# Attention, Fourier mixer and gated MLP in one kernel: every engine's calls in a new written-out order

## The chip, the cores and the metric

The kernel runs on one core of one Trainium2 chip. The metric is device time in microseconds (us). The kernel before takes 518.03 us (median of 3 runs, 517.77 to 520.39).

## The reference

Four batches of 1088 tokens with 128 features go through three stages. The kernel computes in float32, mostly by splitting an operand into a rounded high part and the rest, and adding products of the parts.

```python
# 1 attention with product features, per head of 32 features, 4 heads
phi(x) = outer(S1 @ x, S2 @ x).reshape(64)
kv = sum_s phi(k_s) v_s ;  z = sum_s phi(k_s)
x = (phi(q) @ kv) / (phi(q) @ z + 1e-6)
# 2 Fourier mixer and channel MLP
u = x + real(fft over tokens and features of x)
x = u + relu(((u - mean) / sqrt(var + 1e-6)) @ w1) @ w2
# 3 gated MLP with a product over tokens
h = relu(x @ w_in) ;  u, v = halves of h (512 each)
v = (v - mean) / sqrt(var + 1e-6)
out = (u * (W @ v + b)) @ w_out        # W is 1088 x 1088, over tokens
```

## The kernel before

A batch is held with features on the partitions and its 1088 tokens in three chunks of 384, 352 and 352 columns (`c` = 0, 1, 2). For the product over tokens W is held whole in two parts: `w_hi` and `w_lo` for the first eight blocks of 128 rows, and `w_ta` and `w_tb` for the last 64 rows and the bias. Each block arrives from memory in one of two stage buffers, ScalarE rounds it (`round_w`, L391), GpSimd subtracts to get the low part (`w_rest_of`, L294), and then the stage buffer takes the block after next (`load_w`, L234).

For batch `b` the work is, by helper:

- **front**: `keys`, `kv`, `query`, `numden`, divide, `fold`, `dft_over_d`, `dft_over_s`, `residual`, `center_u`, `variance`. It gives u and its statistics.
- **mlp**: per chunk four `up` and four `down` calls on TensorE, with `hidden` on ScalarE and `h1_rest` on VectorE between them, `u_round`/`u_rest` ahead and `add_mlp` behind.
- **v**: nine calls of `v_half` on TensorE (blocks of 128 tokens), each followed by a chain ScalarE `v_relu_of`, VectorE `v_stats`, ScalarE `v_std_of`, VectorE `v_norm` (L901), ScalarE `v_round_of`, GpSimd `v_rest` (L330). Three buffers of `vn` serve the chain.
- **spatial**: for each chunk `c` and each 128 of the 512 features (`d`) nine blocks `n`, three matmuls for each of the first eight and two for the last: 26 matmuls. For `c` = 0 block `n` needs `v_rest` of block `n`, and in batch 0 also block `n` of W.
- **gate and output**: `gate_u`, `gate` (L914), `project`, `out_copy`, store.

Each of the five engines has one queue and runs it in order; semaphores connect them. TensorE's order is in `start()` and `body(s)`. `start()` does the fronts of batches 0 and 1 and the mlp of batch 0. `body(s)` does v, spatial and output of batch `s`, the mlp of `s+1` beside chunk 0, and the front of `s+2` in the chunks 1 and 2. ScalarE, VectorE and GpSimd have a `start()` and a `body(s)` of their own in the same spirit. Within a body the pieces are placed by loops and fixed slices of the nine blocks. On GpSimd in body 0 the queue holds the low parts of W's last blocks between the `v_rest` calls, then the tail of W (L305) and the bias (L369).

All matmuls stand at one line (L1050), so the groups below are told apart by the names of the tiles: `front<-v_sb` is `kv`, `front<-ds_sb` is `dft_over_s`, `front<-early,w_nd` is `numden`, `front<-u_hi` is `up`, `spatial<-h_hi,wq_hi` is `query`, `spatial<-w_hi,v_hi` is `spatial`.

Of the kernel before, what the change touches and what calls it, by code (L numbers as in the profile page):

```python
# [5 lines left out]
F32 = mybir.dt.float32  # L6
# [29 lines left out]
def mixer_kernel(nc, qT, kT, vN, wk, wq, dft_s, cos_d, sin_d, center, w1, w2, w_in, wT, b_sp, w_out, out):  # L36
    ctx = ExitStack()
    with ctx:
# [32 lines left out]
        class Early:  # L71
# [64 lines left out]
        (ld_const, ld_raw, ld_cen, ld_wq, ld_tab, ld_wk, ld_k0, ld_k1, ld_v, ld_q0, ld_q1, ld_w0, ld_w1, ld_b, setup, w_rounded,  # L136
         w_rest, b_rounded, k_proj, kb_copied, phik_done, kv_done, nd_ready, qa_done, qb_done, qb_copied,
# [66 lines left out]
        def _(sp):  # L204
# [1334 lines left out]
```

## Time and profile before

| what | value |
|---|---|
| median of 3 runs | 518.03 us |
| the profiled execution's own time | 523.25 us |
| its span, first to last instruction | 521.5 us |
| TensorE busy | 470.4 us (90%) |
| VectorE busy | 234.2 us (45%) |
| ScalarE busy | 193.2 us (37%) |
| GpSimd busy | 109.7 us (21%) |
| mean granted clock of TensorE | 0.954 |

The profiled execution lasts 5.2 us longer than the median of the runs; 1.75 us of it lie outside its span. Busy shares are averages over stages that differ, so the span is read in stretches below. TensorE has two clock levels, 1.2 and 2.4 GHz; a granted clock of 0.9 in a stretch is a mix of the two.

### The profile page before, as it was taken

The page shows a single profiled execution, that of the slowest core. Times are in us where ns is not written, and L with a number is a line of the kernel's source. Part 1 is how long each engine was busy: PE and PEld are TensorE (multiplying, and loading weights), DVE is VectorE, ACT ScalarE, POOL GpSimd, SP SyncE. Part 2 cuts the span into 40 slices and gives each one's busy share as a digit, 9 for nine tenths or more (in the row PEclk, how much of TensorE's full clock was granted, in tenths as well). Part 3 has the DMA queues.
Part 4 walks back from the last instruction along what each step waited for, and adds up shares of the span by engine and source line. Part 5 has one row for each costly group of instructions (what it writes and reads, how often), then busy time and mean ns, then how long its engine had stood idle before and what let it go on. Part 6 is the DMA issues. An engine that isn't in the chain of part 4 may idle for free.

```text
span 521.5 us, 6532 instructions
## 1 busy us (share of the span) xinstructions
PE 470.4 (90%) x2486; PEld 423.5 (81%) x2486; DVE 234.2 (45%) x489; ACT 193.2 (37%) x410; POOL 109.7 (21%) x108
## 2 busy tenths in 40 slices
PE   4969677966789979999999979999999999999997
PEld 4858456845689868898998868898998999889996
DVE  2493578355755344146585344146585001652010
ACT  3562483343734143225454133225454111542011
POOL 3212055315554000002334000002334000340000
PEclk9979797878989989999999989999999999999999
DMA  7572012101400000000500000000000000000000
GB/s 211 159 204 86 1 44 83 47 0 43 131 1 1 16 0 0 15 0 2 144 0 1 16 0 0 15 1 2 15 0 1 15 2 14 15 3 15 1 14 15
DMA packets 16356, 17.35 MB, mean 33 GB/s; under 512 B 9727, under 2 KB 13763, under 8 KB 16325
## 3 DMA queue, kind: packets, MB, share of 16 engines
q1 hardware_dynamic: 16325, 16.93, 11.1%
q8 instruction: 20, 0.33, 0.2%
q14 instruction: 11, 0.09, 0.1%
HBM read 14.70 MB, written 2.23 MB: 32 GB/s over the span
## 4 chain that ended last, share of the span: by engine, by line
PE 78%; DVE 7%; ACT 5%; issue 4%; POOL 4%; DMA 1%; SPq 0%; ACTq 0%; POOLq 0%
PE spatial L1050 43%; PE hidden L1050 18%; PE front L1050 17%; POOL v_lo L335 2%; DMA stream<-qT 1%; DVE stream L852 1%; DVE stream L886 1%; DVE early L884 1%; DVE h_lo L874 1%; ACT h_hi L432 1%; POOL w_lo L299 1%; DVE stream L848 1%; ACT stream L454 1%; DVE early L802 1%; POOL v_tb L338 0%
## 5 line engine op out<-in xcount | busy, mean ns | idle before, releaser
L1050 PE MATMUL spatial<-w_hi,v_hi 128*128 128x352 f32 (+1 forms) x384 | 137.0, 357 | 12.0 <-POOL v_lo L335 12.0
L1050 PE MATMUL spatial<-w_hi,v_lo 128*128 128x352 f32 (+1 forms) x384 | 127.8, 333 | 0.0
L1050 PE MATMUL spatial<-w_lo,v_hi 128*128 128x352 f32 (+1 forms) x384 | 127.8, 333 | 0.0
L1050 PEld LDWEIGHTS spatial<-w_hi,v_hi 128*128 128x128 f32 x384 | 74.0, 193 | 18.8 <-issue 14.1
L1050 PEld LDWEIGHTS spatial<-w_lo,v_hi 128*128 128x128 f32 x384 | 74.4, 194 | 3.1 <-issue 0.6
L1050 PEld LDWEIGHTS spatial<-w_hi,v_lo 128*128 128x128 f32 x384 | 73.9, 192 | 0.0
L914 DVE TENSOR_TENSOR late<-spatial,late 128x352 f32<-128x352 f32 (+1 forms) x48 | 25.6, 534 | 94.9 <-ACT late L556 84.6
L335 POOL TENSOR_TENSOR v_lo<-vn,v_hi 128x512 fp32r<-128x512 f32 x32 | 41.6, 1302 | 97.4 <-ACT v_hi L547 97.1
L314 POOL TENSOR_TENSOR u_lo<-stream,u_hi 128x352 fp32r<-128x352 f32 (+1 forms) x12 | 11.6, 967 | 187.4 <-ACT u_hi L491 187.4
L556 ACT ACTIVATE late<-hidden 128x352 f32<-128x352 f32 (+1 forms) x40 | 18.8, 469 | 85.4 <-PE hidden L1050 85.1
L501 ACT ACTIVATE h_hi<-front 128x352 fp32r<-128x352 f32 (+1 forms) x48 | 22.5, 473 | 39.5 <-PE front L1050 38.9
L874 DVE SCALAR_TENSOR_TENSOR h_lo<-front,h_hi 128x352 fp32r<-128x352 f32 (+1 forms) x48 | 24.6, 533 | 25.6 <-ACT h_hi L501 25.6
L299 POOL TENSOR_TENSOR w_lo<-stage,w_hi 128x352 fp32r<-128x352 f32 (+1 forms) x24 | 24.5, 1049 | 44.6 <-ACT w_hi L395 44.6
L901 DVE TENSOR_SCALAR vn<-vn,mv,vr 128x512 f32<-128x512 f32 x36 | 31.8, 882 | 1.3
L893 DVE BATCH_NORM_STATS2 bst<-vn 128x6 f32<-128x512 f32 x36 | 24.8, 690 | 16.0 <-ACT vn L528 15.9
L1050 PE MATMUL hidden<-late,wo_sb 128*128 128x352 f32 (+1 forms) x96 | 31.2, 468 | 0.0
L1050 PEld LDWEIGHTS hidden<-late,wo_sb 128*128 128x128 f32 x96 | 17.9, 189 | 8.5
L528 ACT ACTIVATE vn<-hidden 128x512 f32<-128x512 f32 x32 | 19.0, 593 | 10.3 <-PE hidden L1050 10.3
L547 ACT ACTIVATE v_hi<-vn 128x512 fp32r<-128x512 f32 x32 | 20.0, 626 | 6.4 <-DVE vn L901 6.4
L1050 PE MATMUL hidden<-h_hi,w_hi 128*128 128x352 f32 (+1 forms) x48 | 17.8, 371 | 3.6 <-DVE stream L886 2.8
L442 ACT ACTIVATE vn<-spatial 128x352 f32<-128x352 f32 (+1 forms) x21 | 9.9, 472 | 29.1 <-PE spatial L1050 29.0
L563 ACT ACTIVATE late<-hidden 128x352 f32<-128x352 f32 (+1 forms) x12 | 5.6, 469 | 35.5 <-PE hidden L1050 35.5
(190 smaller groups left out, 858.7 us busy)
## 6 DMA issues: line engine op xcount, KB each, us to landing
stage<-wT SPq DMA_DIRECT2D x8, 544.0 KB, 3.5
stream<-qT SPq DMA_DIRECT2D x4, 544.0 KB, 5.9
v_sb<-vN SPq DMA_DIRECT2D x8, 256.0 KB, 4.4
early<-kT SPq DMA_DIRECT2D x3, 544.0 KB, 4.1
out<-late SPq DMA_DIRECT2D x8, 176.0 KB, 1.8
ds_sb<-dft_s SPq DMA_DIRECT2D x1, 1164.5 KB
out<-late SPq DMA_DIRECT2D x4, 192.0 KB, 1.9
early_next<-kT SPq DMA_DIRECT2D x1, 544.0 KB, 4.6
```

Of the source, the lines that this page charges most:

```text
L299: last = pool.tensor_tensor(w_lo[:, n, t0:t0 + tn], stage[n % 2][:, t0:t0 + tn], w_hi[:, n, t0:t0 + tn].bitcast(F32), ALU.subtract)
L314: pool.tensor_tensor(u_part[1][:, 0:tn], stream(b)[:, t0:t0 + tn], u_part[0][:, 0:tn].bitcast(F32), ALU.subtract).then_inc(u_split, 1)
L335: pool.tensor_tensor(v_lo[:, n, :], vn[:, i % 3, :], v_hi[:, n, :].bitcast(F32), ALU.subtract).then_inc(v_ready, 1)
L501: act.activation(h1_part[0][:, k % 2, 0:tn], hidden_bank(k)[:, 0:tn], ACT.Relu).then_inc(h1_rounded, 1)
L528: act.activation(vn[:, i % 3, :], v_bank(n)[:, :], ACT.Relu).then_inc(v_relu, 1)
L547: act.activation(dst, vn[:, i % 3, :], ACT.Copy).then_inc(v_rounded, 1)
L556: act.activation(u_sb[:, i % 2, 0:tn], gate_bank(c, d)[:, 0:tn], ACT.Relu).then_inc(u_relu, 1)
L874: nc.vector.scalar_tensor_tensor(out=h1_part[1][:, k % 2, 0:tn], in0=hidden_bank(k)[:, 0:tn], scalar=0.0, in1=h1_part[0][:, k % 2, 0:tn].b ...
L893: link(nc.vector.bn_stats(bst[:, i % 2, :], vn[:, i % 3, :]))
L901: nc.vector.tensor_scalar(vn[:, i % 3, :], vn[:, i % 3, :], mv[:, i % 2, 0:1], vr[:, i % 2, :], ALU.subtract, ALU.mult).then_inc(vn_done, 1)
L914: nc.vector.tensor_tensor(gT[:, d, 0:tn], s_bank(c, d)[:, 0:tn], u_sb[:, i % 2, 0:tn], ALU.mult).then_inc(gate_done, 1)
L1050: return nc.tensor.matmul(out, lhsT, rhs, start=start, stop=stop)
```

## The change

Three things are changed in the source.

1. Helpers that did several steps are split: `kv` and `query`'s companions by head pair, `dft_over_d` in three and `dft_over_s` in four parts, `project` in four, `residual` in two, `numden_copy` in `num_copy` and `den_copy`, `divide` in `den_invert` and `divide`, `w_rest_of` by column chunk. The matmuls and their operands are the same.
2. `start()` and `body(s)` are gone on every engine. Each engine's calls stand one below the other for the whole kernel, in a new order, the loads and stores of SyncE too.
3. The low part of W's last 64 rows and of the bias is computed on VectorE (`w_tail_rest`, `b_rest`), no longer on GpSimd, with a semaphore `w_tail` of its own. ScalarE's table for the square root is asked for just ahead of the first `deviation` and not at the very start.

```diff
-            def w_rest_of(n):
+            def w_rest_of(n, c):
+                t0, tn = CHUNKS[c]
                 pool.wait_ge(w_rounded, n + 1)
-                if n < NT - 1:
-                    for t0, tn in CHUNKS:
-                        last = pool.tensor_tensor(w_lo[:, n, t0:t0 + tn], stage[n % 2][:, t0:t0 + tn],
-                                                  w_hi[:, n, t0:t0 + tn].bitcast(F32), ALU.subtract)
-                    last.then_inc(w_rest, 1)
-                else:
-                    pool.wait_ge(w_rest, n)
-                    for t0, tn in CHUNKS:
-                        last = pool.tensor_tensor(w_ta[TAIL:P, t0:t0 + tn], stage[n % 2][TAIL:P, t0:t0 + tn],
-                                                  w_ta[TAIL:P, t0:t0 + tn].bitcast(F32), ALU.subtract)
-                    last.then_inc(w_rest, 1)
+                pool.tensor_tensor(w_lo[:, n, t0:t0 + tn], stage[n % 2][:, t0:t0 + tn],
+                                   w_hi[:, n, t0:t0 + tn].bitcast(F32), ALU.subtract).then_inc(w_rest, 1)
...
+            def w_tail_rest():
+                dve.wait_ge(w_rounded, NT)
+                nc.vector.tensor_tensor(w_ta[TAIL:P, :], stage[(NT - 1) % 2][TAIL:P, :],
+                                        w_ta[TAIL:P, :].bitcast(F32), ALU.subtract).then_inc(w_tail, 1)
+            def b_rest():
+                dve.wait_ge(b_rounded, 2)
+                nc.vector.tensor_tensor(w_tb[BONE:BONE + 1, :], b_row[BONE:BONE + 1, :],
+                                        w_tb[BONE:BONE + 1, :].bitcast(F32), ALU.subtract).then_inc(w_tail, 1)
...
+            def first_table():
+                act.wait_ge(setup, 5)
+                act.activation(vr[:, 0, :], eps[:], ACT.Sqrt)
```

TensorE in the front of batch 0. In the kernel before, `spatial<-v_sb` is `kv` of batch 1, `front<-ds_sb` the transform over the tokens of batch 0, `spatial<-q_next` a `query` of batch 1 and `front<-stream_57,cen_sb` the first `center_u` of batch 0:

```order
L1050 MATMUL spatial<-v_sb,early_next 128x128 x18
L1050 MATMUL front<-ds_sb,early 128x273 x6
L1050 MATMUL spatial<-q_next_91,wq_hi 128x384
L1050 MATMUL spatial<-q_next_91,wq_lo 128x384
L1050 MATMUL spatial<-q_next_91,wq_hi 128x384
L1050 MATMUL spatial<-q_next_91,wq_lo 128x384
L1050 MATMUL front<-ds_sb,early 128x273 x6
L1050 MATMUL spatial<-q_next_91,wq_hi 128x384
L1050 MATMUL spatial<-q_next_91,wq_lo 128x384
L1050 MATMUL spatial<-q_next_91,wq_hi 128x384
L1050 MATMUL spatial<-q_next_91,wq_lo 128x384
L1050 MATMUL front<-stream_57,cen_sb 128x384
```

After the change the same rows of the queue, from the first `query` of batch 1 on:

```order
L1545 MATMUL spatial<-q_next_91,wq_hi 128x384
L1545 MATMUL spatial<-q_next_91,wq_lo 128x384
L1545 MATMUL spatial<-q_next_91,wq_hi 128x384
L1545 MATMUL spatial<-q_next_91,wq_lo 128x384
L1545 MATMUL front<-ds_sb,early 128x273 x12
L1545 MATMUL spatial<-v_sb,early_next 128x128 x18
L1545 MATMUL front<-stream_57,cen_sb 128x384
L1545 MATMUL spatial<-q_next_91,wq_hi 128x384
L1545 MATMUL spatial<-q_next_91,wq_lo 128x384
L1545 MATMUL spatial<-q_next_91,wq_hi 128x384
L1545 MATMUL spatial<-q_next_91,wq_lo 128x384
L1545 MATMUL front<-stream_57,cen_sb 128x352 x2
```

The twelve matmuls of `dft_over_s` now stand together ahead of the eighteen of `kv(1)`, and the three `center_u` follow closely, with only one `query` between them.

ScalarE in body 1, the front of batch 3 before the change. `vn<-spatial` is the copy for a `query`, `early<-front` and `stream_58<-front` are the four copies behind `numden(3, 0)`, `h_hi<-stream_58` the rounding of q for chunk 2, `late<-hidden` a `gate_u`:

```order
L442 ACTIVATE vn<-spatial 128x352
L451 ACTIVATE early<-front 64x384
L452 ACTIVATE early<-front 64x384
L453 ACTIVATE stream_58<-front 64x384
L454 ACTIVATE stream_58<-front 64x384
L432 ACTIVATE h_hi<-stream_58 64x352 x2
L442 ACTIVATE vn<-spatial 128x352 x2
L556 ACTIVATE late<-hidden 128x352
```

The same place after the change, from the rounding of q for chunk 2 on:

```order
L514 ACTIVATE h_hi<-stream_58 64x352 x2
L644 ACTIVATE late<-hidden 128x352
L523 ACTIVATE vn<-spatial 128x384
L644 ACTIVATE late<-hidden 128x352
L523 ACTIVATE vn<-spatial 128x352 x2
L539 ACTIVATE stream_58<-front 64x384
L540 ACTIVATE stream_58<-front 64x384
L523 ACTIVATE vn<-spatial 128x352
L531 ACTIVATE early<-front 64x384
L532 ACTIVATE early<-front 64x384
```

The rounding of q for chunk 2 and the copies of both `query` calls of chunk 1 now stand ahead of the copies behind `numden(3, 0)`.

GpSimd in body 0 before the change. `v_lo<-vn` is `v_rest`, `w_lo<-stage` a piece of `w_rest_of`, `w_ta` and `w_tb` the tail of W and the bias, `u_lo` a `u_rest`:

```order
L335 TENSOR_TENSOR v_lo<-vn,v_hi 128x512
L299 TENSOR_TENSOR w_lo<-stage_89,w_hi 128x384
L299 TENSOR_TENSOR w_lo<-stage_89,w_hi 128x352 x2
L335 TENSOR_TENSOR v_lo<-vn,v_hi 128x512 x2
L299 TENSOR_TENSOR w_lo<-stage_90,w_hi 128x384
L299 TENSOR_TENSOR w_lo<-stage_90,w_hi 128x352 x2
L335 TENSOR_TENSOR v_lo<-vn,v_hi 128x512
L314 TENSOR_TENSOR u_lo<-stream_58,u_hi 128x352
L305 TENSOR_TENSOR w_ta<-stage_89,w_ta 64x384
L305 TENSOR_TENSOR w_ta<-stage_89,w_ta 64x352 x2
L335 TENSOR_TENSOR v_lo<-vn,v_hi 128x512 x2
L314 TENSOR_TENSOR u_lo<-stream_58,u_hi 128x352
```

The same place after the change:

```order
L377 TENSOR_TENSOR v_lo<-vn,v_hi 128x512
L348 TENSOR_TENSOR w_lo<-stage_89,w_hi 128x384
L348 TENSOR_TENSOR w_lo<-stage_89,w_hi 128x352
L377 TENSOR_TENSOR v_lo<-vn,v_hi 128x512 x2
L348 TENSOR_TENSOR w_lo<-stage_89,w_hi 128x352
L348 TENSOR_TENSOR w_lo<-stage_90,w_hi 128x384
L348 TENSOR_TENSOR w_lo<-stage_90,w_hi 128x352
L377 TENSOR_TENSOR v_lo<-vn,v_hi 128x512
L356 TENSOR_TENSOR u_lo<-stream_58,u_hi 128x352
L348 TENSOR_TENSOR w_lo<-stage_90,w_hi 128x352
L377 TENSOR_TENSOR v_lo<-vn,v_hi 128x512
L356 TENSOR_TENSOR u_lo<-stream_58,u_hi 128x352
```

The tail and the bias are gone from this queue, and the pieces of W's blocks 6 and 7 are spread between the `v_rest` calls.

## Rows read from the trace of the kernel before

**Rows 1.** The page, its line of busy engines.

```profile
PE 470.4 (90%) x2486; PEld 423.5 (81%) x2486; DVE 234.2 (45%) x489; ACT 193.2 (37%) x410; POOL 109.7 (21%) x108
```

**Rows 2.** Windows: width; busy us (instructions) of PE, PEld, DVE, ACT, POOL; clock, DMA share, GB/s.

```profile
0.00:34.60 34.60, 22.54 (x110) 18.91 (x110) 17.12 (x37) 16.86 (x36) 8.78 (x16) 0.99 0.75 210
34.60:64.80 30.20, 26.17 (x114) 20.75 (x114) 15.53 (x29) 12.05 (x23) 7.17 (x7) 0.79 0.13 44
64.80:110.90 46.10, 34.41 (x151) 28.00 (x152) 30.92 (x66) 24.38 (x51) 19.65 (x20) 0.87 0.15 49
110.90:167.90 57.00, 46.99 (x225) 43.27 (x226) 30.23 (x61) 27.70 (x56) 27.33 (x24) 0.90 0.15 40
167.90:243.30 75.40, 71.56 (x397) 64.35 (x396) 29.25 (x65) 22.45 (x49) 0.12 (x1) 0.95 0.02 6
243.30:286.40 43.10, 41.86 (x230) 39.06 (x228) 28.28 (x59) 21.73 (x50) 17.49 (x16) 1.00 0.16 44
286.40:360.70 74.30, 70.47 (x396) 63.37 (x396) 29.01 (x65) 22.49 (x49) 0.17 (x1) 0.98 0.02 6
360.70:445.90 85.20, 83.98 (x472) 79.04 (x472) 32.96 (x69) 26.79 (x61) 17.46 (x16) 1.00 0.02 7
445.90:521.50 75.60, 72.42 (x401) 66.71 (x399) 20.92 (x46) 18.78 (x40) 11.58 (x9) 1.00 0.03 11
```

**Rows 3.** Waits of TensorE over the span: total us, times, longest.

```profile
PE spatial L1050 <- POOL v_lo L335: 12.0, 6, 4.1
...
PE spatial L1050 <- DVE early L802: 6.8, 2, 3.4
...
PE front L1050 <- DVE stream L852: 5.0, 3, 1.8
```

**Rows 4.** Timeline of TensorE, 34 to 66 us: start, duration, operation, idle before.

```profile
39.86 5.10 PE L1050 MATMUL spatial<-v_sb,early_next 128*128 128x128 f32 x36
...
44.88 3.03 PE L1050 MATMUL front<-ds_sb,early 91*128 91x273 f32 x12
...
64.84 0.41 PE L1050 MATMUL front<-u_hi,w_hi 128*128 128x384 f32 x1 [0.78 <-issue]
```

**Rows 5.** Timeline of VectorE at 33 us: a fold subtraction over 543 columns.

```profile
33.85 0.72 DVE L825 TENSOR_TENSOR early<-stream 128x543 f32<-128x543 f32 x1
```

**Rows 6.** Timeline of TensorE around its hole in body 1.

```profile
310.69 0.63 PE L1050 MATMUL spatial<-h_hi,wq_hi 128*128 128x352 f32 x1 [3.39 <-DVE early L802]
...
311.12 0.49 PE L1050 MATMUL spatial<-h_hi,wq_lo 128*128 128x352 f32 x1
...
316.16 0.32 PE L1050 MATMUL spatial<-h_hi,wq_hi 128*128 128x352 f32 x1
```

**Rows 7.** Timeline of ScalarE just ahead of that hole.

```profile
305.89 0.49 ACT L451 ACTIVATE early<-front 64x384 f32<-64x384 f32 x1 [2.11 <-PE front L1050]
...
308.92 0.46 ACT L442 ACTIVATE vn<-spatial 128x352 f32<-128x352 f32 x1
```

**Rows 8.** Timeline of VectorE, two normalisations: GpSimd quiet, GpSimd in w_lo.

```profile
108.23 0.55 DVE L901 TENSOR_SCALAR vn<-vn,mv,vr 128x512 f32<-128x512 f32 x1
...
117.98 1.31 DVE L901 TENSOR_SCALAR vn<-vn,mv,vr 128x512 f32<-128x512 f32 x1
```

**Rows 9.** Groups by line and timeline of GpSimd: the tail of W and bias.

```profile
L305 POOL TENSOR_TENSOR w_ta<-stage,w_ta 64x352 fp32r<-64x352 f32 (+1 forms) x3 | 3.0, 1035 | 1.6 <-issue 1.6
...
151.57 2.53 POOL L369 TENSOR_TENSOR w_tb<-stage,w_tb 1x1088 fp32r<-1x1088 f32 x1
```

**Rows 10.** Groups (busy us, mean ns) and DMA issues (KB, us to landing): a W block.

```profile
L299 POOL TENSOR_TENSOR w_lo<-stage,w_hi 128x352 fp32r<-128x352 f32 (+1 forms) x24 | 24.5, 1049 | 44.6 <-ACT w_hi L395 44.6
...
L395 ACT ACTIVATE w_hi<-stage 128x1088 fp32r<-128x1088 f32 x8 | 8.9, 1107 | 0.3 <-DMA stage<-wT 0.3
...
stage<-wT SPq DMA_DIRECT2D x8, 544.0 KB, 3.5
```

**Rows 11.** Timeline of ScalarE at the start: the table load.

```profile
0.74 1.28 ACT L726 ACT_TABLE_LOAD   x1 [0.74 <-PEq L1532]
```

More of the change, by code:

```diff
@@ L372, in _ @@
[L372 to L387 removed]
+            v_rest(0, 1)
@@ L803, in features_q, with den_invert @@
                                         ALU.mult).then_inc(phiq_done, 1)
+            def den_invert(b, c):
+                dve.wait_ge(den_copied, b * NC + c + 1)
+                link(invert(early(b).rden[:, c, 0:CHUNKS[c][1]], CHUNKS[c][1]))
             def divide(b, c):
@@ L1043, in _ @@
-            start()
-            for s in range(B):
-                body(s)
+            q_rest(0, 0, 0)
+            features_k(0, 0)
+            q_rest(0, 0, 1)
+            q_rest(0, 1, 0)
+            q_rest(0, 1, 1)
+            features_k(0, 1)
+            q_rest(0, 2, 0)
+            q_rest(0, 2, 1)
+            features_q(0, 0, 0)
+            features_q(0, 0, 1)
+            weights_nd(0)
+            features_q(0, 1, 0)
+            features_q(0, 1, 1)
+            den_invert(0, 0)
@@ new lines, in _ @@
+            den_invert(1, 1)
+            add_mlp(0, 0)
+            divide(1, 1)
+            den_invert(1, 2)
+            h1_rest(0, 1, 0)
+            divide(1, 2)
+            h1_rest(0, 1, 1)
+            fold(1)
+            inverse(0, 1)
+            h1_rest(0, 1, 2)
+            h1_rest(0, 1, 3)
+            add_mlp(0, 1)
+            h1_rest(0, 2, 0)
+            h1_rest(0, 2, 1)
+            v_stats(0, 0)
+            cos_sin(1, 0)
+            v_norm(0, 0)
+            h1_rest(0, 2, 2)
@@ new lines, in _ @@
+            q_rest(2, 1, 1)
+            q_rest(2, 2, 0)
+            features_q(2, 1, 0)
+            gate(0, 1, 1)
+            features_q(2, 1, 1)
+            q_rest(2, 2, 1)
+            features_q(2, 2, 0)
+            features_q(2, 2, 1)
+            gate(0, 1, 2)
+            den_invert(2, 0)
+            den_invert(2, 1)
+            den_invert(2, 2)
+            divide(2, 0)
+            divide(2, 1)
+            divide(2, 2)
+            fold(2)
+            gate(0, 1, 3)
+            cos_sin(2, 0)
@@ new lines, in _ @@
+            query(1, 0, 0)
+            dft_over_s(0, 0, 1)
+            dft_over_s(0, 0, 0)
+            dft_over_s(0, 1, 1)
+            dft_over_s(0, 1, 0)
+            kv(1, 0)
+            kv(1, 1)
+            center_u(0, 0)
+            query(1, 0, 1)
+            center_u(0, 1)
+            center_u(0, 2)
+            query(1, 1, 0)
+            up(0, 0, 0)
+            variance(0, 0)
+            query(1, 1, 1)
+            numden(1, 0)
+            up(0, 0, 1)
+            variance(0, 1)
```

2101 lines of the change are left out of this document (1467 added, 634 removed).

## The prediction

> **What bounds the kernel now.** I read the page first, then the busy time by stretch, then who TensorE waited for, then its timeline at the holes. The page says 90% busy for TensorE and 45% for the next engine [rows 1]. So TensorE's work sets a floor, and what a new order can give back is TensorE's idle time (521.5 - 470.4 = 51.1 us) and the matmuls that run at the low clock behind a hole. The stretches [rows 2] show where this is. I name them A to I in their order.
>
> - A (0 to 34.6, first loads, front of batch 0 up to its fold): idle 12.1 us.
> - B (to 64.8, the transform of batch 0 and the start of front 1): idle 4.0, granted clock 0.79.
> - C (to 110.9, mlp of batch 0 beside front 1): idle 11.7, clock 0.87.
> - D (to 167.9, body 0 up to its chunk 0): idle 10.0, clock 0.90.
> - E and G (the rest of bodies 0 and 1): idle 3.8 each.
> - F (the stretch of body 1 that answers to D): idle 1.2, clock 1.00.
> - H and I (to the end): idle 1.2 and 3.2.
>
> D and F do almost the same matmuls, 225 and 230 of them, and D takes 57.0 us where F takes 43.1. That pair is the best measure of what waiting costs here. In none of the stretches is VectorE over 67% busy (30.92 of 46.1 in C), ScalarE over 53% or GpSimd over 48%. The waits are therefore latency: chains over four engines with too little other work between two links. The longest kinds are `spatial` for `v_rest` (12.0 us), `query` for the features (6.8 us) and `center_u` for the residual (5.0 us) [rows 3].
>
> **The change, part by part.** No matmul is added or removed, so the sum is over idle and slow time. It is made against the profiled execution, 523.25 us.
>
> *A, costed at 0.* The chain of front 0 has the same calls on VectorE and ScalarE up to the fold. The rounding of wq now stands behind the copies of `keys(0)` on ScalarE, and `divide` is split so that `den_invert` can start before the numerator copy. These pull in opposite directions; as an estimate from the piece sizes (a GpSimd subtraction of 1.05 us [rows 10], a ScalarE copy of 0.46 us [rows 7]) I bound it by 1.5 us to either side.
>
> *B, gain 7.* `kv(1)` takes TensorE from 39.86 for 5.10 us, and the first `dft_over_s(0)` starts only behind it at 44.88 [rows 4]. In the new queue it stands ahead of `kv(1)`, with one `query` before it, so the transform can start about 4 us earlier, and `kv(1)` fills the time in which VectorE makes the residual. Then the old queue has `numden(1, 0)`, two `variance` and two `query` between the first `center_u` and the first `up` at 64.84, each with a wait of its own. In the new one `up(0, 0, 0)` comes behind the three `center_u` and two `query`. That is another 3 us after deducting the TensorE work that it jumps over. Ends: 4 (the first step alone) and 10.
>
> *C, gain 7.6.* Floor 34.4 us (TensorE's own busy time, part of it slow), now 46.1. VectorE has 30.9 us to do here and that in one queue, so I do not expect the floor. I take 38.5, where VectorE would be 80% busy. Ends: 0 and 11.7.
>
> *D, gain 11.* F's 43.1 us is what the same calls take when they are fed. Body 0 has W's last blocks, its tail and the bias besides. On GpSimd the tail and bias cost 3.0 + 2.53 = 5.5 us [rows 9] in the queue that the 12.0 us of waits point to. They go to VectorE. Two subtractions over 1088 columns there are 2 x 1088/543 x 0.72 = 2.9 us [rows 5], and they stand late, behind the last `v_norm`, where `spatial` of block 8 alone needs them. The pieces of W's blocks 6 and 7 are spread between `v_rest` calls, so that at most two (2.1 us) stand ahead of one instead of three. And the mlp of batch 1 is interleaved with `spatial`. I take 43.1 + 2.9 = 46.0. Ends: 5 and 13.9.
>
> What this move costs in the other direction shows in `v_norm`. It takes 0.55 us with GpSimd quiet and 1.31 us while GpSimd is in `w_lo` [rows 8]. The Trainium skill (SBUF — State Buffer, section Who interferes with whom) says that VectorE and GpSimd share a port pair as an exclusive lock, and that a VectorE operation with two SBUF inputs blocks against a GpSimd one that reads SBUF. The trace agrees in direction, a lengthening of 0.76 us. By that rule each of the two moved subtractions may wait for or hold up one GpSimd call, and the gain of D would be about 2 us smaller.
>
> *E and G, gain 5 each.* The hole in body 1 is 3.39 us long, and the matmuls behind it last 0.49 and not 0.32 us [rows 6]. About ten of them are slow before the clock is back; at up to 0.17 each, less their overlap, I take 1.3 us more. ScalarE has the four copies behind `numden` from 305.89 and the rounding of q for chunk 2, and only then at 308.92 the copy that `query` needs [rows 7]. In the new queue the rounding and both copies stand ahead of these four. Body 0 has the same hole. 3.39 + 1.3 + 0.4 for the short wait behind = 5. Ends: 2 (a part comes back at another link) and 5.5.
>
> *F, H, I.* Gain 1 for F's wait for `v_tb`, 0.5 for H and I together. I's idle time is mostly the last gate, copy and store, which stand as before.
>
> *The table load.* It is one more instruction of 1.28 us [rows 11] ahead of the first `deviation`, in C, where ScalarE idles 21.7 us. I cost it at 0; without this cover it costs 1.3. By the Trainium skill (ScalarE: Activation LUTs, section What ACT_TABLE_LOAD costs) a switch of set takes about 2.66 us with its drain; by that the uncovered price would be twice as high.
>
> *New waits.* Queues are in order, and orders this fine have many links. I deduct one hole of the size known here, 3.4 us.
>
> Sum: 7 + 7.6 + 11 + 5 + 1 + 5 + 0.5 - 3.4 = 33.7. The profiled execution would take 489.5 us. The profiled execution before lies 5.2 us over the median, so the median is forecast at **484 us**. With every upper end (10 + 11.7 + 13.9 + 5.5 + 1 + 5.5 + 1.5 + 1.5, no new wait) the gain is 50.6 us, a median of 467; with every lower end (4 + 0 + 5 + 2 + 0 + 2 + 0 - 1.5 - 3.4) it is 8, a median of 510.
>
> **The rivals.**
>
> 1. *Start-up stays chain-bound.* B gains 4, C 2, D 5, the bodies 11, minus 1: 21 us, median 497. For it: in C two three-deep engine chains (hidden and h1; copies, invert, divide) share VectorE's one queue at 67% already. Against: each engine idles a third of C and more.
> 2. *Nearly every hole closes.* 47 us, median 471. For it: F shows a fed stretch at 97% busy and clock 1.00. Against: VectorE would have to be 90% busy in C.
> 3. *Slower: W's loads in ScalarE's queue.* A `round_w` placed too early parks ScalarE until GpSimd has freed the stage buffer and the block has landed: 3.15 + 3.5 + 1.1 = 7.8 us [rows 10]. Everything of front 1 and mlp 0 stands behind it. If this happened for all six blocks from 2 to 7 it would cost 46.8 us against the 37.1 gained, with the new hole 3.4: 13.1 us slower than before, median 531. It decides from the fifth block parked on. Against it: W has 8 blocks x 3.15 = 25 us of GpSimd work spread over 100 us, and ScalarE waited only 0.3 us for W's loads so far [rows 10].
> 4. *The gain is handed back.* The buffers are the same (three `vn`, two stage buffers, two banks for `spatial`), and each new early start may meet a full buffer later. Then the time stays at 518. Against: E and G's hole comes from ScalarE's order alone.
>
> **How the numbers follow.** Forecast 0.58, rival 1 0.20, rival 2 0.11, rival 3 0.07, rival 4 0.04. The forecast's own range is 477 to 492. The range over all takes in rivals 1 and 2: 468 to 503. Within 0.5% (2.6 us, about what a measurement of this kernel can tell from no change) is rival 4; slower is rival 3; the rest is faster: 0.89, 0.04, 0.07.
>
> **What would show it.** B: `dft_over_s(0)` starts near 41 and the first `up` near 56 to 58. C: the first `spatial` near 96. D: `keys(2)` near 142. E and G: no wait of `query` over 1 us, granted clock 1.00. On VectorE `w_tail_rest` and `b_rest` near 1.45 us each. TensorE's busy time falls below 460 us, since fewer matmuls are slow, and its idle time is about 25 us. The forecast is wrong if C or D keep idle times near 10 us (rival 1), or if ScalarE shows waits for the W loads of over 3 us (rival 3).

## The result and the profile after

| | before | after |
|---|---|---|
| median, us (range, runs) | 518.1 (517.77 to 520.39, 4) | 471.12 (470.98 to 471.59, 4) |
| span of the profiled execution, us | 521.5 | 469.3 |
| TensorE busy, us | 470.4 | 449.2 |
| TensorE idle, us | 51.1 | 20.1 |

The ratio is 0.909, with a 95% interval of 0.906 to 0.911. The kernel is 47 us faster. The forecast was 34 us. The time is the one that rival 2 gave (471), and it lies inside the range of 468 to 503.

The page of the kernel after answers to [rows 1]. The lines are busy time by engine, the granted clock in 40 slices, and the shares of the chain that ended last:

```profile
PE 449.2 (96%) x2486; PEld 408.8 (87%) x2486; DVE 224.3 (48%) x491; ACT 191.2 (41%) x411; POOL 103.1 (22%) x104
...
PEclk9998999999999999999999999999999999999999
...
PE 92%; ACT 3%; DVE 2%; DMA 1%; issue 1%; POOL 1%; SPq 0%; ACTq 0%; POOLq 0%
```

The matmul records are the same 2486, but TensorE is busy for 21.2 us less. Most of this is matmuls that ran at the low clock before. A smaller part comes from the waits: a 352-column matmul is recorded with 0.32 us but the next one starts 0.16 us behind it, so one that stands ahead of a wait counts 0.16 us more, and there are 21 such waits fewer (33 and 12); as an estimate that is 3 to 5 us. The other 31.0 us of the 52.2 between the two spans are idle time. Whoever counts idle time alone sees three fifths of the gain.

To say where it came from, both traces are best cut at points that mean the same in both. TensorE's first `spatial` matmul of a body and its first one of chunk 1 (352 columns) are such points. Ahead of the first `spatial` the queue held 252 matmul instructions before and holds 258 now. Ahead of the first one of chunk 1 it holds 462 in both. In body 1 the cuts stand at 802 and 1008 before and at 801 and 1006 now. The kernel before, cut at these points in bodies 0 and 1 (columns as in [rows 2]):

```profile
0.00:110.93 110.93, 83.12 (x375) 67.70 (x376) 63.60 (x130) 53.32 (x108) 35.59 (x43) 0.88 0.33 98
110.93:166.29 55.36, 45.38 (x214) 41.63 (x215) 29.33 (x59) 26.14 (x53) 26.08 (x22) 0.90 0.16 41
166.29:245.97 79.68, 75.84 (x416) 67.75 (x416) 32.65 (x74) 25.42 (x57) 3.49 (x5) 0.96 0.02 5
245.97:284.76 38.79, 37.55 (x209) 35.63 (x208) 24.81 (x50) 19.02 (x44) 15.37 (x14) 1.00 0.18 49
284.76:521.50 236.74, 228.52 (x1277) 210.76 (x1276) 83.83 (x180) 69.33 (x152) 29.21 (x25) 0.99 0.02 8
```

The kernel after at the same points:

```profile
0.00:94.27 94.27, 77.19 (x385) 63.13 (x385) 60.70 (x130) 56.25 (x111) 32.43 (x41) 0.98 0.38 115
94.27:130.80 36.53, 36.53 (x208) 35.56 (x206) 27.71 (x58) 22.87 (x47) 20.69 (x19) 1.00 0.23 63
130.80:203.56 72.76, 72.60 (x413) 64.97 (x413) 33.21 (x75) 27.85 (x63) 6.38 (x7) 1.00 0.10 29
203.56:240.27 36.71, 36.71 (x210) 35.62 (x208) 22.08 (x52) 16.41 (x37) 12.25 (x11) 1.00 0.02 6
240.27:469.30 229.03, 226.21 (x1279) 209.55 (x1278) 80.60 (x179) 67.85 (x154) 31.33 (x28) 1.00 0.02 8
```

I call the five stretches start-up, body 0 chunk 0, body 0 rest, body 1 chunk 0, and end. They give 16.7 + 18.8 + 6.9 + 2.1 + 7.7 = 52.2 us. The largest piece is body 0's chunk 0. It was idle for 10.0 us and clocked at 0.90, and now it is busy from its first to its last us at 1.00. A part of this piece only changed its place. Six matmul instructions that stood behind the first `spatial` stand ahead of it now: a `center_u` and two `variance` of batch 1, and three of a `v_half`. An unrounded float32 matmul passes its columns twice. So counted, chunk 0 held 82,752 columns before and holds 79,040 now, and at the rate of the new stretch (36.53 us for 79,040) the difference is about 1.7 us. As a measure of the order, 18.8 is 1.7 too high and the start-up's 16.7 is 1.7 too low.

Who TensorE still waits for in the kernel after (total us, times, longest), against [rows 3]:

```profile
PE front L1545 <- DMA early<-kT: 5.6, 1, 5.6
PE front L1545 <- DVE early L1140: 2.5, 1, 2.5
PE spatial L1545 <- POOL wq_lo L342: 2.2, 1, 2.2
PE front L1545 <- ACT stream L540: 2.1, 1, 2.1
PE front L1545 <- DVE h_lo L1198: 2.0, 2, 1.5
PE hidden L1545 <- ACT early L569: 1.2, 2, 0.9
```

All three kinds of [rows 3] have left the head of the list: there is no wait for `v_rest`, none of a `query` for the features, and `center_u` waits once, for 1.2 us, where it waited 5.0. Of the 20.1 us that are still idle, 17.1 lie ahead of the first `spatial` and 12.3 of these in the first 35 us, where batch 0's front has nothing beside it.

### The profile page after: what moved, and what is told of

It is laid out like the page before. It is cut to its first block, busy times and chain, and to the rows that moved or that the text cites. A ratio compares the mean times of both kernels' runs of the same rounds, so it can differ in the third digit from the quotient of the medians.

```text
span 469.3 us, 6542 instructions
## 1 busy us (share of the span) xinstructions
PE 449.2 (96%) x2486; PEld 408.8 (87%) x2486; DVE 224.3 (48%) x491; ACT 191.2 (41%) x411; POOL 103.1 (22%) x104
## 4 chain that ended last, share of the span: by engine, by line
PE 92%; ACT 3%; DVE 2%; DMA 1%; issue 1%; POOL 1%; SPq 0%; ACTq 0%; POOLq 0%
PE spatial L1545 50%; PE front L1545 21%; PE hidden L1545 21%; DMA early<-kT 1%; DVE turned L1062 0%; ACT early L569 0%; ACT early_next L532 0%; ACT early_next L531 0%; POOL v_lo L377 0%; ACT L670 0%; POOL wq_lo L342 0%; DVE early_next L1064 0%; ACT w_hi L478 0%; DVE h_lo L1198 0%; ACT q_next L514 0%
## 5 line engine op out<-in xcount | busy, mean ns | idle before, releaser
L1545 PE MATMUL spatial<-w_hi,v_hi 128*128 128x352 f32 (+1 forms) x384 | 132.0, 344 | 0.0
L1545 PE MATMUL spatial<-w_hi,v_lo 128*128 128x352 f32 (+1 forms) x384 | 125.6, 327 | 0.0
L1545 PE MATMUL spatial<-w_lo,v_hi 128*128 128x352 f32 (+1 forms) x384 | 125.4, 327 | 0.0
L1545 PEld LDWEIGHTS spatial<-w_hi,v_hi 128*128 128x128 f32 x384 | 72.1, 188 | 3.8 <-POOL v_lo L377 0.2
L1545 PEld LDWEIGHTS spatial<-w_lo,v_hi 128*128 128x128 f32 x384 | 72.3, 188 | 3.4
L644 ACT ACTIVATE late<-hidden 128x352 f32<-128x352 f32 (+1 forms) x40 | 18.7, 468 | 96.5 <-PE hidden L1545 56.4
L365 POOL TENSOR_TENSOR x_lo<-stream,x_hi 128x352 fp32r<-128x352 f32 (+1 forms) x12 | 11.6, 970 | 151.7 <-ACT x_hi L601 104.7
L1198 DVE SCALAR_TENSOR_TENSOR h_lo<-front,h_hi 128x352 fp32r<-128x352 f32 (+1 forms) x48 | 24.9, 526 | 19.1 <-ACT h_hi L588 18.8
L1545 PE MATMUL hidden<-late,wo_sb 128*128 128x352 f32 (+1 forms) x96 | 33.5, 471 | 0.0
L1225 DVE TENSOR_SCALAR vn<-vn,mv,vr 128x512 f32<-128x512 f32 x36 | 24.9, 691 | 1.3
L1545 PE MATMUL front<-u_hi,w_hi 128*128 128x352 f32 (+1 forms) x48 | 17.2, 359 | 2.2 <-DVE h_lo L1198 2.0
```

Of the source, the lines that this page charges most:

```text
L644: act.activation(u_sb[:, i % 2, 0:tn], gate_bank(c, d)[:, 0:tn], ACT.Relu).then_inc(u_relu, 1)
L1198: nc.vector.scalar_tensor_tensor(out=h1_part[1][:, k % 2, 0:tn], in0=hidden_bank(k)[:, 0:tn], scalar=0.0, in1=h1_part[0][:, k % 2, 0:tn].b ...
L1225: nc.vector.tensor_scalar(vn[:, i % 3, :], vn[:, i % 3, :], mv[:, i % 2, 0:1], vr[:, i % 2, :], ALU.subtract, ALU.mult).then_inc(vn_done, 1)
L1545: return nc.tensor.matmul(out, lhsT, rhs, start=start, stop=stop)
```

## The experiments

Each run was timed beside the kernel before. "Time" is the median in us, with the range and the number of runs. `old order` below means the helpers split as in the kernel after, with the calls of all five engines in the order of before, call by call.

| label | what | time | ratio to before (95%) |
|---|---|---|---|
| e1_old_order | old order, tail on GpSimd | 518.97 (516.46 to 520.75, 10) | 0.999 (0.996 to 1.002) |
| e2_old_order_tail_dve | e1, tail and bias on VectorE | 516.33 (513.41 to 518.43, 10) | 0.995 (0.992 to 0.998) |
| e11_new_until_spatial | new order to the first `spatial`, old behind | 493.92 (492.69 to 495.75, 4) | 0.952 (0.948 to 0.956) |
| e3_new_start_old_rest | new order to chunk 1 of body 0, old behind | 485.49 (484.52 to 486.15, 4) | 0.935 (0.931 to 0.939) |
| e4_old_start_new_rest | the other way round | 502.49 (497.86 to 502.98, 4) | 0.966 (0.960 to 0.972) |
| e5_new_order_tail_pool | after, tail and bias on GpSimd | 471.21 (470.97 to 471.69, 4) | 0.907 (0.903 to 0.912) |
| e8_old_hole_closed | e1, ScalarE's copies reordered | 510.45 (510.22 to 510.68, 4) | 0.983 (0.978 to 0.988) |
| e10_old_filler | e1, filler matmuls in the two holes | 515.71 (513.12 to 517.83, 12) | 0.994 (0.992 to 0.997) |
| e9_old_kv_behind_dft | e1, `kv(1)` behind `dft_over_s(0)` | 514.33 (509.94 to 514.53, 4) | 0.989 (0.984 to 0.994) |
| e6_table_first | after, table load at the start | 470.45 (469.67 to 472.15, 6) | 0.906 (0.902 to 0.910) |
| e7_table_and_wq_first | e6, wq loaded ahead of q | 471.3 (470.54 to 472.34, 6) | 0.908 (0.904 to 0.911) |
| e12_new_filler | e6, filler matmuls in the start | 468.31 (467.38 to 470.28, 5) | 0.903 (0.899 to 0.907) |

### Which of the three edits it is

**e1_old_order.** Only the split of the helpers is left of the change. The start of body 0 on GpSimd, as it stands in e1:

```diff
             v_rest(0, 3)
             u_rest(1, 1)
+            w_tail_rest()
             v_rest(0, 4)
             v_rest(0, 5)
             u_rest(1, 2)
+            b_rest()
             v_rest(0, 6)
```

> The split helpers of the change, but the calls of all five engines in the order of the kernel before, tail of W and bias on GpSimd, table load first. Theory (the gain is order): 518 us, within 2. Rival (finer semaphores of the split helpers let engines start earlier on their own): under 513.

It takes 518.97 us beside 519.11 for the kernel before. The split by itself does nothing that 10 runs can tell from no change. This also makes e1 the right base for the runs below, and its profiled execution a second look at the old order:

```profile
0.00:106.61 106.61, 80.16 (x376) 65.08 (x376) 64.14 (x130) 53.26 (x108) 35.58 (x43) 0.91 0.35 102
106.61:161.98 55.37, 45.42 (x214) 41.67 (x215) 29.29 (x59) 26.20 (x53) 26.14 (x22) 0.90 0.16 41
```

The second row is that of before to 0.01 us. The first is 4.3 us shorter. So the 16.7 us between the start-ups of before and after are not all the order's. Four more traces have the old start-up: the first `spatial` stands at 104.68 (e4), 107.56 (e2), 107.91 (e8) and 107.99 (e10). The six traces with the new one (after, e3, e5, e6, e7, e11) have it at 94.14 to 95.58. With e1 the order gives 12.3 us; over all these pairs but before's own it is 9 to 14. What lengthens a start-up in one execution and not in another is not shown.

**e2_old_order_tail_dve.** From e1 the tail and the bias go to VectorE:

```diff
-                for t0, tn in CHUNKS:
-                    last = pool.tensor_tensor(w_ta[TAIL:P, t0:t0 + tn], stage[(NT - 1) % 2][TAIL:P, t0:t0 + tn],
-                                              w_ta[TAIL:P, t0:t0 + tn].bitcast(F32), ALU.subtract)
+                nc.vector.tensor_tensor(w_ta[TAIL:P, :], stage[(NT - 1) % 2][TAIL:P, :],
+                                        w_ta[TAIL:P, :].bitcast(F32), ALU.subtract).then_inc(w_tail, 1)
...
             v_norm(0, 8)
+            w_tail_rest()
             h1_rest(1, 2, 2)
             h1_rest(1, 2, 3)
             add_mlp(1, 2)
+            b_rest()
             gate(0, 0, 0)
```

> As the old order with split helpers, but the low parts of W's tail and bias on VectorE behind the last v_norm of batch 0. Theory: 5.5 us leave GpSimd's queue in body 0, of which 2 to 5 us are on the path: 513 to 516. Rival (the tail is the main brake of body 0): under 510. Rival (port lock and VectorE's load eat it): 518.

It takes 516.33 us, 2.8 less than the kernel before. Two rows of its waits of TensorE:

```profile
PE spatial L1545 <- POOL v_lo L377: 7.7, 5, 3.8
PE spatial L1545 <- DVE w_tb L1190: 2.5, 1, 2.5
```

The waits for `v_rest` fall from 12.0 to 7.7 us. The largest part of this is one wait in chunk 0 that stood behind the tail of W and falls from 3.42 to 0.60 us. A new wait of 2.5 us for the bias on VectorE takes part of this back.

**e5_new_order_tail_pool.** The kernel after, with the two pieces back on GpSimd:

```diff
# GpSimd
             u_rest(1, 2)
+            b_rest()
...
+            w_tail_rest()
             v_rest(0, 8)
# VectorE
-            w_tail_rest()
...
-            b_rest()
```

> The new order, but the low parts of W's tail and bias on GpSimd, between the last v_rest calls of batch 0. Theory (the move to VectorE hardly matters once the queue is ordered; it was worth 2.8 us in the old order): 471 to 474 us. Rival (the new order lives from it): over 476.

It takes 471.21 us beside the 471.12 of the kernel after, although the two pieces take 2.80 + 3.02 us of GpSimd here. Once the order is new, `v_rest` has slack and no one waits for these pieces, on either engine. The edit is worth 2.8 us in the old order and nothing that the runs can tell in the new. Such worths do not add.

### Where in the program the order pays

**e11_new_until_spatial, e3_new_start_old_rest.** Each engine's calls stand in the new order up to a point, and all others behind in the old one. TensorE in e11 at its cut (the other engines are cut at the calls that feed this one: `v_round_of(0, 0)`, `v_norm(0, 1)`, `v_rest(0, 0)`):

```diff
 # up to here as in the kernel after, from here as before
             spatial(0, 0, 0, 0, 1)
             spatial(0, 0, 1, 0, 1)
```

> New order on all engines until the first spatial call, old order (tail on VectorE) behind. Against the old order with that tail (516.3) and the new order until chunk 1 of body 0 (485.5) it parts the start-up's 31 us. Theory by the landmarks (the first spatial stands at 110.93 before and 94.27 after, with more done): 497 to 501, so 17 for the stretches A to C and 13 for D. Rival (D has most): over 505.

In e3 the cut on TensorE is at `spatial(0, 1, 0, 0, 1)`, the start of chunk 1.

> New order on all engines until chunk 1 of body 0 starts, old order for all calls behind. Theory (most of the gain is start-up and body 0's chunk 0, where TensorE idled 37.8 of 168 us and ran slow): 482 us, from 478 to 488. Rival (half of it comes from the bodies): over 492.

e2 takes 516.33, e11 493.92, e3 485.49, after 471.12. The differences are 22.4, 8.4 and 14.4 us. The first two stretches of e2:

```profile
0.00:107.56 107.56, 82.40 (x375) 66.85 (x376) 64.42 (x130) 53.51 (x108) 35.89 (x43) 0.90 0.35 101
107.56:161.03 53.47, 45.23 (x215) 41.02 (x215) 31.22 (x61) 26.44 (x54) 20.31 (x18) 0.89 0.16 43
```

The same two of e11:

```profile
0.00:95.09 95.09, 79.06 (x385) 64.41 (x385) 62.13 (x132) 56.44 (x112) 35.02 (x44) 0.95 0.39 114
95.09:139.36 44.27, 39.28 (x207) 36.74 (x206) 30.06 (x58) 24.62 (x51) 20.04 (x18) 0.96 0.20 52
```

And of e3, where the second row is that of the kernel after:

```profile
0.00:95.58 95.58, 77.67 (x384) 63.87 (x385) 60.81 (x130) 56.32 (x111) 32.41 (x41) 0.96 0.39 114
95.58:132.11 36.53, 36.53 (x207) 35.56 (x206) 27.70 (x58) 22.89 (x47) 20.69 (x19) 1.00 0.23 63
```

In e11 chunk 0 of body 0 runs in the old order and still takes 44.3 us and not 53.5. Of the 22.4 us that come from the order ahead of the first `spatial`, 12.5 are gained ahead of it and 9.2 behind it. The new order of the chunk itself gives 7.7 more (44.27 to 36.53). Of the 9.2 about 1.7 are the six matmul instructions that moved ahead of the cut.

What is handed over at the cut is seen on the v chain. These rows give the duration in ns (shortest, median, longest), then the first and the last start. The old start-up, in e2:

```profile
L1217 DVE BATCH_NORM_STATS2 bst<-vn x36: 678/694/696, 100.1 to 459.6; 128x6 f32<-128x512 f32 x36
...
L348 POOL TENSOR_TENSOR w_lo<-stage,w_hi x24: 922/996/1461, 34.8 to 127.9; 128x352 fp32r<-128x352 f32 x16, 128x384 fp32r<-128x384 f32 x8
```

The new one, in e11:

```profile
L1217 DVE BATCH_NORM_STATS2 bst<-vn x36: 661/694/696, 80.9 to 437.6; 128x6 f32<-128x512 f32 x36
...
L348 POOL TENSOR_TENSOR w_lo<-stage,w_hi x24: 927/946/1285, 41.6 to 102.3; 128x352 fp32r<-128x352 f32 x16, 128x384 fp32r<-128x384 f32 x8
```

The first block of v reached its statistics 7.5 us ahead of the first `spatial` in e2 (100.1 and 107.56), and 14.2 us ahead in e11 (80.9 and 95.09). The last piece of W's low part began 20.3 us behind the first `spatial`, and 7.2 us behind in e11.

What held the chain up in the old chunk 0 is not GpSimd's own work alone. One round of it in the kernel before, over three engines:

```profile
115.47 0.58 ACT L482 ACTIVATE early<-hidden,eps 128x384 f32<-128x384 f32 x1 [4.33 <-PE hidden L1050]
115.95 1.10 ACT L395 ACTIVATE w_hi<-stage 128x1088 fp32r<-128x1088 f32 x1
...
117.13 2.95 POOL L299 TENSOR_TENSOR w_lo<-stage,w_hi 128x384 fp32r<-128x384 f32 x3 [6.34 <-ACT w_hi L395]
...
121.45 0.41 PE L1050 MATMUL spatial<-w_hi,v_hi 128*128 128x384 f32 x1 [4.05 <-POOL v_lo L335]
```

ScalarE stood still for 4.33 us at `deviation(1, 0)`, which needs `variance(1, 0)` of TensorE, and that one stood behind the first `spatial` calls in TensorE's queue. `round_w` and `v_round_of` waited behind it in ScalarE's queue. GpSimd was idle for 6.34 us until they came, did the three pieces of W in 2.95 us, then the `v_rest`, and only then could TensorE go on. The next round is alike, with 6.42 us of ScalarE at `deviation(1, 1)`. The waits of ScalarE for this in chunk 0, in e2 and in e11:

```profile
ACT early L569 <- PE hidden L1545: 14.0, 3, 7.2
...
ACT early L569 <- PE hidden L1545: 1.2, 1, 1.2
```

The kernel before has 13.0 us of them and the kernel after none. With two of the three `variance` calls ahead of the first `spatial`, TensorE's waits for `v_rest` in chunk 0 fall from 7.3 us in e2 to 2.2 us in e11. No run moves the `variance` calls alone, so how much of the gain is theirs and how much is that of the earlier v chain is not shown.

**e4_old_start_new_rest.** The old order up to chunk 1 of body 0, the new one behind it.

> Old order (tail on VectorE) until chunk 1 of body 0 starts, new order behind. Theory: only the two holes in front of a query and small waits close, 10 to 13 us: 503 to 507. Rival (the bodies give half): under 495.

It takes 502.49 us, 13.8 less than e2. e3 gave 14.4 for the same part from the other side. The traces say the same: from the first `spatial` of chunk 1 to the end, e4 takes 338.5 us (157.50 to 496.04) and so does the kernel after (130.80 to 469.3). The bodies and the start do not depend on each other.

### The hole in the bodies

**e8_old_hole_closed.** In e1, on ScalarE, in the fronts of batches 2 and 3:

```diff
-            query(2, 1, 0)
-            den_copy(2, 0)
-            num_copy(2, 0)
...
+            query(2, 1, 0)
...
+            den_copy(2, 0)
+            num_copy(2, 0)
```

The two copies of `query` and the rounding of q for chunk 2 now stand ahead of the four copies behind `numden`.

> The old order with one thing moved in bodies 0 and 1: ScalarE rounds q for chunk 2 and copies for the second query of chunk 1 ahead of the four copies behind numden of chunk 0. Theory (ScalarE's order alone makes the hole of 3.39 us and the slow matmuls behind it): 9 us less than the old order, 509 to 511. Rival (the hole moves on to the next link): under 4 us less.

It takes 510.45 us, 8.5 less than e1, 4.2 per hole on average. TensorE at the place of the hole in e1:

```profile
305.72 0.45 PE L1551 MATMUL spatial<-h_hi,wq_hi 128*128 128x352 f32 x1 [2.90 <-DVE early L1136]
305.97 0.49 PE L1551 MATMUL spatial<-h_hi,wq_lo 128*128 128x352 f32 x1
```

The same `query` in e8:

```profile
299.33 0.40 PE L1551 MATMUL spatial<-h_hi,wq_hi 128*128 128x352 f32 x1
```

The wait is gone, and with it the eleven matmuls of 0.49 us behind it. Body 0 behind its chunk 0, in e1 and in e8:

```profile
161.98:241.50 79.52, 76.16 (x417) 67.95 (x416) 32.82 (x74) 25.44 (x57) 3.48 (x5) 0.96 0.02 5
...
164.01:237.94 73.93, 73.40 (x416) 65.43 (x416) 32.81 (x74) 25.34 (x57) 3.48 (x5) 1.00 0.02 6
```

That is 5.6 us, and the same stretch of body 1 falls from 78.36 to 74.00, by 4.4. A few calls moved per batch, on one engine, give 8.5 of the 47 us.

**e10_old_filler.** How much of a hole's price is the clock? In e1, 20 matmuls into a bank that is overwritten behind them fill each hole. They compute nothing that is used:

```diff
+            def filler(b):
+                t0, tn = CHUNKS[1]
+                pe.wait_ge(gate_done, (b * NC + 1) * K2 + 1)
+                for _ in range(20):
+                    mm(s_bank(1, 2)[:, 0:tn], v_hi[:, 0, 0:P], w_hi[:, 0, t0:t0 + tn], True, True)
...
+            filler(0)
             query(2, 2, 0)
```

> The old order with 20 matmuls of 352 columns, whose result is overwritten, in each of the two holes of 3.4 us ahead of the query of chunk 2. They last 3.2 us and only fill the hole. Theory (the hole costs its length and then slow matmuls, 1.3 us each): 2 to 3 us less than the old order, 516. Rival (the slow matmuls are not caused by the hole, or cost nothing): the same 519, or more.

It takes 515.71 us, 3.3 less than e1 and 2.6 less than the kernel before beside it. This is 1.3 to 1.6 us a hole on average. The intervals of e1 and e10 just overlap, so the mechanism rests on the rows too (TensorE, body 0, and then body 0 behind its chunk 0):

```profile
185.73 3.39 PE L1551 MATMUL spatial<-w_hi,v_hi 128*128 128x352 f32 x20
188.96 0.32 PE L1551 MATMUL spatial<-h_hi,wq_hi 128*128 128x352 f32 x1
...
163.36:240.19 76.83, 76.39 (x436) 68.67 (x436) 32.72 (x74) 25.41 (x57) 3.47 (x5) 1.00 0.02 6
```

Behind the filler the matmuls of the same `query` take 0.32 us where they took 0.49 to 0.63. The granted clock of the stretch rises from 0.96 to 1.00, and the stretch is 2.7 us shorter than in e1 (76.83 and 79.52). The one of body 1 is 1.5 us shorter (76.90 and 78.36). Useless work of 3.4 us in a hole makes the kernel faster.

### The first step of the start-up

**e9_old_kv_behind_dft.** In e1, on TensorE, with `weights_nd(1)` moved behind `residual(0, 1)` on VectorE to match:

```diff
-            kv(1, 0)
-            kv(1, 1)
+            query(1, 0, 0)
             dft_over_s(0, 0, 1)
...
-            query(1, 0, 0)
...
+            kv(1, 0)
+            kv(1, 1)
```

> The old order with kv of batch 1 behind dft_over_s of batch 0 on TensorE, a query ahead of that, and weights_nd(1) behind the residual on VectorE. Theory of stretch B (its first step is worth 4 us alone): 514 to 516. Rival (the old queue's next links take it back): 518 to 520.

It takes 514.33 us, 4.6 less than e1 and 4.0 less than the kernel before beside it. The interval of its ratio allows 3 to 8 us. This agrees with the forecast's lower end for B, which stood for this step alone.

### What is left in the new order

**e6_table_first.** The table load goes back to the very start:

```diff
+            first_table()
...
-            first_table()
             deviation(0, 0)
```

> The new order with the square-root table asked for at the very start. In the trace after, the load of 1.28 us stands at 56.53 with deviation right behind it and TensorE waits 0.94 us for a deviation. Theory (the load is on the path there): 470.2 us, 0.9 less. Rival (covered, as predicted): 471.1.

It takes 470.45 us, 0.7 less than after, which the two ranges do not tell apart. TensorE's wait for `deviation` falls from 1.2 to 0.3 us.

**e7_table_and_wq_first.** From e6, the load and the rounding of wq ahead of q's, against the 2.2 us wait for `wq_lo`:

```diff
-            load_q(0)
             load_wq()
+            load_q(0)
```

> As the one with the table first, and wq loaded ahead of q and rounded ahead of everything, as in the kernel before. TensorE waited 2.22 us for wq's low part at 11.82; before it started at 11.36. Theory (the first chain is on the path to the end): another 0.5 us less, 469.7. Rival (ScalarE's copies behind take it up): no change against the one with the table first.

It takes 471.3 us, no less than e6 (the ranges overlap). The wait for `wq_lo` is gone, and TensorE waits 1.3 + 0.4 us for VectorE's `h_hi` instead. A link was taken out and the next one, delayed by it, took its place.

**e12_new_filler.** From e6, matmuls into the bank `hidden`, which is overwritten behind them, in the two holes of batch 0's front:

```diff
+            def filler(m):
+                for _ in range(m):
+                    mm(XP[1][:, :], wq_sb[0][:, 0, 0, :], wq_sb[0][:, :, :, :].rearrange("p a x f -> p (a x f)"), True, True)
...
             numden(0, 1)
+            filler(8)
             numden(0, 2)
             keys(1)
+            filler(10)
             dft_over_d(0, 0)
```

> The new order, table first, and matmuls whose result is overwritten in two holes of the start: 8 ahead of numden(0, 2) (hole 2.1 us) and 10 ahead of dft_over_d(0) (hole 2.5 us). Theory (after that hole the granted clock is 0.50 until 38.1 and dft_over_d runs slow, on the path): 1.5 us less than with the table first alone, 469.0. Rival (fillers delay what stands behind by as much): 470.5 or more.

It takes 468.31 us, 2.1 less than e6 and 9.7% less than the kernel before it, and is the fastest kernel here. The intervals of the ratios of e6 and e12 overlap, and their ranges of times do by 0.6 us, so the size of the step is less sure than its sign. TensorE there in the kernel after:

```profile
29.18 1.42 PE L1545 MATMUL front<-early,w_nd 128*128 128x352 f32 x4 [2.06 <-ACT stream L540]
...
35.07 2.87 PE L1545 MATMUL front<-cd_sb,early 128*91 128x128 f32 x12 [2.48 <-DVE early L1140]
...
35.00:38.00 3.00, 2.93 (x14) 2.93 (x15) 2.91 (x4) 1.20 (x3) 0.00 (x0) 0.50 0.05 16
```

And in e12, with the filler in its first row:

```profile
32.10 2.56 PE L1545 MATMUL hidden<-wq_hi 128*128 128x512 f32 x10
34.65 1.55 PE L1545 MATMUL front<-cd_sb,early 128*91 128x128 f32 x12
```

Behind its two holes the kernel after has a granted clock of 0.50, the lower level of 1.2 GHz, from 35 to 38 us, and runs these twelve matmuls of `dft_over_d` in 2.87 us. With the holes filled the clock stays at 1.00 and they take 1.55. Part of this is lost at once to a wait of 1.1 us for a copy on ScalarE: `dft_over_s(0)` starts at 39.54 in e12 and at 40.10 in the kernel after.

## Why the prediction was right, and which step was not

The direction and the bound held, and so did the mechanisms of B, E and G. The time fell into the range, but the forecast said 34 us and the gain is 47, and the largest piece, D, was understood only in part. The table sets the steps against e1's profiled execution (516.8 us, old order), whose start-up is 4.3 us shorter than that of before.

| step | forecast | measured |
|---|---|---|
| start-up (A, B, C) | 14.6 | 12.3 (with 1.7 more work in it) |
| D, body 0 chunk 0 | 11.0 (5 to 13.9) | 18.8 (1.7 of it moved work) |
| E, body 0 rest | 5 | 6.8 |
| F, body 1 chunk 0 | 1 | 2.1 |
| G, H, I | 5.5 | 7.5 |
| new waits | -3.4 | 0 |
| sum | 33.7 | 47.5 |

**The failed step is D's floor.** The prediction took "43.1 us is what the same calls take when they are fed" from F, added 2.9 for the tail and the bias, and called 13.9 the upper end. The stretch takes 36.5 us and gains 18.8, above that end. Even without the moved 1.7 it gains 17.1. Three things were wrong with the floor, and they add up to the miss of 7.8 us.

- The windows of D and F were not cut at the same points. D began at its first `spatial` (110.93), F 2.7 us ahead of its own (243.3 and 245.97). Cut alike, F takes 38.8 us and not 43.1, and D 55.4 and not 57.0. That is 4.3 - 1.6 = 2.7 us.
- The 2.9 us for the tail and the bias were added to TensorE's time. They are work of VectorE, which has room: 27.71 us busy of 36.53. e5 shows that no one waits for them. The durations themselves were well sized (1.29 us each, 1.45 forecast). That is 2.9 us.
- F was better fed than D, but not fully. It took 38.8 us for 79,872 columns of matmuls (counted in the queue as above). Body 0's chunk 0 now takes 36.5 us for 79,040. Of these 2.3 us, 1.24 are F's idle time and some 0.4 the fewer columns; the rest is open.

2.7 + 2.9 + 2.3 = 7.9.

**The place of D's gain was wrong too.** It was looked for in the chunk's own order and in GpSimd's queue. e11 shows that 9.2 us of it (7.5 without the moved work) come from calls ahead of the first `spatial`. And the prediction did not name ScalarE's 13.0 us at `deviation` in this chunk, for which GpSimd itself stood idle. Of what it did name, the tail and the bias are worth 2.8 us (e2), and the three pieces of W do lie on the chain (2.95 us in the rows above). `keys(2)`, expected near 142, starts at 131.77.

**Start-up.** 12.3 against 14.6, with landmarks that fit: `dft_over_s(0)` at 40.10 (41 forecast), the first `up` at 53.82 (56 to 58), the first `spatial` at 94.27 (96). B's first step was worth its 4 us (e9: 4.0 to 4.6). B and C as a whole can't be held apart, since the order moved `numden(1, 0)` and a `query` from ahead of the first `up` to behind it; only their sum means something. It was sized on an execution whose start-up was 4.3 us longer than e1's, and 1.7 us of work moved into it; either can make up most of the 2.3 us that it lies too high, and executions differ by as much.

**The cap on VectorE.** C was kept at 38.5 us because VectorE "would be 80% busy", and rival 2 was held back for the same reason. From 54 to 94 us VectorE is 78% busy (31.04 of 40.00), which is near that cap. But at the cuts above it is busy for 60.70 of 94.27 us, less than the 63.60 before. It was no bound, and that was the one thing held against rival 2. The prediction also says that each engine idles a third of C and more; TensorE idled a quarter (11.7 of 46.1 us).

**E and G.** The hole was read rightly: ScalarE's order alone makes it (e8: 5.6 us in E and 4.4 in G by the traces, 8.5 together by the times; 5 forecast for each). The slow clock behind it was sized for G and not for E: filling it gives 1.5 us in G and 2.7 in E (e10), 1.3 forecast for each. In all, TensorE was busy for 75.84 us in E at a clock of 0.96, and now it is for 72.60.

**New waits.** 3.4 us were deducted for a hole that an order this fine might bring. None came: from 94 us to 395 us TensorE is idle 0.2 us. Rival 3 did not show either; ScalarE waits 1.2 us for W's loads between 54 and 94 us, 0.7 at most at once.

**The table load.** It was costed at 0. The rows of ScalarE in the kernel after:

```profile
56.53 1.28 ACT L670 ACT_TABLE_LOAD   x1
57.83 0.20 ACT L670 ACTIVATE vr<-eps 128x1 f32<-128x1 f32 x1
57.94 0.56 ACT L569 ACTIVATE early<-hidden,eps 128x384 f32<-128x384 f32 x1
```

TensorE waits 0.94 us for this `deviation`, so the load is not quite covered. e6, without it, has a median 0.7 us lower, within the scatter of its runs. The next instruction starts 0.02 us behind the load. The Trainium skill (ScalarE: Activation LUTs, section What ACT_TABLE_LOAD costs) counts 2.66 us for a switch, about 1.28 of it the load and 1.38 a drain. The trace agrees on the load and shows no time for a drain, so the price here is 1.28, and the measurement decides.

**The shared port.** The prediction feared 2 us. The two subtractions on VectorE take 1.29 us each. One of them has a GpSimd call beside it:

```profile
122.53 1.29 DVE L1184 TENSOR_TENSOR w_ta<-stage,w_ta 64x1088 fp32r<-64x1088 f32 x1
...
123.24 1.73 POOL L380 TENSOR_TENSOR v_tb<-vn,v_ta 64x512 fp32r<-64x512 f32 x1 [3.48 <-ACT v_ta L635]
```

The same `v_tb` takes 1.29 us in e5, where the tail stands on GpSimd. The Trainium skill (SBUF — State Buffer, section Who interferes with whom) says that a VectorE instruction with two inputs in SBUF contends with a GpSimd one that reads SBUF. The trace agrees, and the size here is 0.44 us. It moved no end: e5 and after differ by 0.1 us. The row of the prediction is another case, as `v_norm` reads one tensor only, but it also lengthens beside GpSimd:

```profile
L901 DVE TENSOR_SCALAR vn<-vn,mv,vr x36: 545/667/1992, 108.2 to 467.9; 128x512 f32<-128x512 f32 x36
...
L1225 DVE TENSOR_SCALAR vn<-vn,mv,vr x36: 545/547/1541, 83.0 to 413.1; 128x512 f32<-128x512 f32 x36
```

Before (L901), 29 of the 36 overlap a GpSimd instruction, now (L1225) 17 do by more than 0.1 us. All that overlap none take 0.55 us.

## What to carry to other kernels

Compare two stretches only when both are cut at the same instruction of the same queue, and give a floor in matmuls at the high clock, not in the busy time of a trace that still has slow matmuls and idle time in it. Work that another engine does with room to spare adds nothing to the floor. When a stretch waits for a chain, follow it past the engine that is named first, as that one may be idle itself: here the waits for GpSimd began in ScalarE's queue, and there with TensorE. Look for the gain ahead of the stretch too, in what is done before it starts. Where a hole can't be closed, matmuls whose result is overwritten may pay, as in the two cases here.

## What had not been expected of the hardware

- Matmuls that compute nothing pay. In two holes of 2.9 us, 20 matmuls each gave 2.6 to 3.3 us in all by the times (e10); 18 in the start gave about 2.1 (e12), which is less sure.
- The 36 `v_norm` took 31.8 us in all before and 24.9 after. It is their place in time: with the tail and the bias back on GpSimd they take 25.1 (e5).
- Executions with the same calls ahead of the first `spatial` differ there: it stands at 104.68 to 110.93 us in six traces with the old start-up. From there to the end the traces of before and e1, two different programs, agree to 0.4 us (410.6 and 410.2).
- The kernel after varies less from run to run: 0.6 us over 4 runs, where the kernel before varies 2.6 over 4, and 6.1 over the 19 beside e1.
